# Chunked delta-rule attention, SoLU MLP and routed experts on one core: the chain to the first solve rearranged

### Which function is being tuned?

```python
k_n = k / (np.linalg.norm(k, axis=-1, keepdims=True) + 1e-06)
for t in range(S):                                   # 768 steps, 2 x 8 heads of 48
    y[:, :, t] = einsum('bhd,bhde->bhe', q_t, state)
    v_old = einsum('bhde,bhd->bhe', state, k_n_t)
    state += beta_t * outer(k_n_t, v_t - v_old)
x = y rows of 384
h = x @ w_in; solu = h * softmax(h); x = layernorm(solu) * g_ln @ w_out
out = gate * expert(x)     # 8 experts, argmax of x @ w_gate, relu(x @ w1) @ w2, float32
```

### What was edited?

- The clearing of PSUM is two operations of four banks; the first grams wait for the first only.
- `odd_blocks`/`systems` of group 0 copy the odd blocks bank by bank, two copies of 32x256 per engine as soon as half of the grams are there (`k_half`), two at the end.
- The epsilon and the square of the norms are made by two ScalarE operations behind the square root; VectorE keeps the transpose, the reciprocal and the product.
- `T1u` is stored with the unit innermost.
- The copy of the rows in `TT64` for group 0 is shared: VectorE takes one block, ScalarE the other; the clearing too is shared by GpSimd and VectorE.
- `between`, `lower_block` and the copies behind them go in two halves of 16 units; the first solve waits for the first half of the joined factor, the next for the second.
- On VectorE, `mask_first` and `systems(1)` now stand behind `lower_block(0)`; on ScalarE, `cross_blocks(1)` and `roots(1)` do.

```diff
 def odd_blocks(g):                                   # ScalarE
-    act.wait_ge(kk, 4 * (g + 1))
-    for c in range(1 if g == 0 else 2):
-        b = block(2 * c + 1)
-        last = act.activation(grams_at(g)[b, :, 0:BL], grams_at(g)[b, :, BL:CH], ACT.Copy)
+    if g == 0:
+        b = block(1)
+        for i in range(2):
+            if i:
+                act.wait_ge(kk, 4)
+            else:
+                act.wait_ge(k_half, 4)
+            for par in range(2):
+                o = bank_of_grams(2 * par + i)
+                last = act.activation(o[b, :, 0:BL], o[b, :, BL:CH], ACT.Copy)
...
-    act.activation(nq[:], flat[:, 0:BL * BL:BL + 1], ACT.Sqrt).then_inc(root_done, 1)
+    act.activation(nq[:], flat[:, 0:BL * BL:BL + 1], ACT.Sqrt).then_inc(root_step, 1)
...
+    act.activation(nq2[:], nq[:], ACT.Square, bias=tiny[:]).then_inc(root_done, 1)
+    act.activation(nq1[:], nq[:], ACT.Identity, bias=tiny[:]).then_inc(root_done, 1)
...
-    for c in range(2):                               # lower_rows
+    for c in range(1 if g == 0 else 0, 2):
...
-    act.wait_ge(m1, 2 * (g + 1))                     # between
-    act.activation(M1s, blocks_at, ACT.Copy, scale=-1.0).then_inc(e_m1, 1)
+    o = slice(NU // 2 * h, NU // 2 * (h + 1))
+    act.wait_ge(m1, 4 * g + 2 * h + 2)
+    act.activation(M1s[:, o], blocks_at[:, o], ACT.Copy, scale=-1.0).then_inc(e_m1, 1)
...
 def lower_block(g):
-    act.wait_ge(pp, 2 * (g + 1))
-    act.activation(TT64[block(0), :, 1], blocks_at[block(0)], ACT.Copy).then_inc(e_tt, 1)
+    for h in range(2):
+        act.wait_ge(pp, 4 * g + 2 * h + 2)
+        act.activation(joined_in(TT64[block(0)], h), blocks_of(block(0), h), ACT.Copy).then_inc(e_tt, 1)
...
 odd_blocks(1)                                        # ScalarE's order
+between(0, 0)
 lower_rows(0)
-between(0)
+between(0, 1)
+lower_block(0)
+cross_blocks(1)
 roots(1)
-cross_blocks(1)
-lower_block(0)
...
-    dve.wait_ge(root_done, g + 1)                    # VectorE, scales
-    link(dve.tensor_scalar(nq[:], nq[:], 1e-6, None, ALU.add))
-    link(dve.transpose(nr[:], nq[:]))
-    link(dve.tensor_tensor(nq2[:], nq[:], nq[:], ALU.mult))
+    dve.wait_ge(root_done, 2 * g + 1)
     link(dve.reciprocal(nq2[:], nq2[:]))
+    dve.wait_ge(root_done, 2 * g + 2)
+    link(dve.transpose(nr[:], nq1[:]))
...
-    dve.transpose(T1u[:].rearrange("p u j -> p j u"), Ts.rearrange("p i j -> p j i")).then_inc(t_ready, 1)
+    dve.transpose(T1u[:], Ts.rearrange("p i j -> p j i")).then_inc(t_ready, 1)
...
-dve.memset(PS[:, :, :], 0.0).then_inc(ps_clear, 1)
+for k in range(2):
+    dve.memset(PS[:, 4 * k:4 * k + 4, :], 0.0).then_inc(ps_clear, 1)
...
 place_rows(0)                                        # VectorE's order
+dve.wait_ge(td_ready, 1)
+dve.tensor_copy(TT64[block(1), :, 1], TT64[block(1), :, 0]).then_inc(d_tb, 1)
 scale_v(0)
+dve.wait_ge(e_tb, 1)
+dve.memset(TT64[block(3), :, 0], 0.0).then_inc(z_tt, 1)
+lower_block(0)
+systems(1)
 mask_first()
-systems(1)
-lower_block(0)
 dve.wait_ge(w_hi, 1)
 dve.tensor_tensor(w_out_l[:], w_raw, w_out_h[:].bitcast(F32), ALU.subtract).then_inc(w_lo, 1)
...
-    for u in range(NU):                              # TensorE, between
-        for c in range(2):
-            a, b = block(2 * c), block(2 * c + 1)
-            last = pe.matmul(blocks_at[b, u], GX[g % 2][a, u], T1u[a, u], start=True, stop=True)
-            if u == NU - 1:
-                last.then_inc(m1, 1)
+    for h in range(2):
+        for v, u in half_units(h):
+            for c in range(2):
+                a, b = block(2 * c), block(2 * c + 1)
+                last = pe.matmul(blocks_at[b, v], GX[g % 2][a, u], T1u[a, :, u], start=True, stop=True)
+                if v % (NU // 2) == NU // 2 - 1:
+                    last.then_inc(m1, 1)
...
-    pe.wait_ge(e_tt, g + 1)                          # TensorE, attention
-    pe.wait_ge(d_tt, g + 1)
-    pe.wait_ge(z_tt, g + 1)
+    pe.wait_ge(e_tt, 2 * g + 1)
+    pe.wait_ge(d_tt, 2 * g + 1)
+    pe.wait_ge(z_tt, 2 * (g + 1))
...
     solve(g, 1)
+    pe.wait_ge(e_tt, 2 * g + 2)
+    pe.wait_ge(d_tt, 2 * g + 2)
     solve(g, 0)
...
 pe.wait_ge(ps_clear, 1)
 grams(0)
+pe.wait_ge(ps_clear, 2)
 scores(0)
```

More of the change, by code:

```diff
@@ L84, in build @@
         bound = sb("bound", [P, CT + 1])
+        tiny = sb("tiny", [P, 1])
         tokn = sb("tokn", [P, NT])
@@ L121, in build @@
         passed = sem("passed")
-        r_var, r_std, r_sub, r_exp, r_hot, r_cnt, slots_ready, r_pick, e_lg, r_sum, r_total, exact = sems("r_var r_std r_sub r_exp r_hot r_cnt slots_ready r_pick e_lg r_sum r_total exact")
+        r_var, r_std, r_sub, r_exp, r_hot, r_cnt, slots_ready, r_pick, e_lg, r_sum, r_total, exact, k_half, d_tb, root_step = sems("r_var r_std r_sub r_exp r_hot r_cnt slots_ready r_pick e_lg r_sum r_total exact k_half d_tb root_step")
         ld_w1 = [sem(f"ld_w1_{i}") for i in range(2)]; ld_w2 = [sem(f"ld_w2_{i}") for i in range(2)]
@@ L154, in build @@
         Tm = sa("Tm", [P, BL * BL])
-        T1u = sa("T1u", [P, NU, BL])
+        T1u = sa("T1u", [P, BL, NU])
         QG = sa("QG", [P, max(HP * P + 2 * B * NP * D, KF * RW)])
@@ L191, in build @@
         rowst = s1("rowst", [P, 2, DM])
-        nq = s1("nq", [P, BL]); nq2 = s1("nq2", [P, BL]); gamT = s1("gamT", [P, BL]); nr = s1("nr", [P, BL])
+        nq = s1("nq", [P, BL]); nq2 = s1("nq2", [P, BL]); nq1 = s1("nq1", [P, BL]); gamT = s1("gamT", [P, BL]); nr = s1("nr", [P, BL])
         mx = s1("mx", [P, NI]); stat = s1("stat", [P, NI, 2]); mean = s1("mean", [P, NI])
@@ L215, in grams_at, with bank_of_grams @@
             return PS[:, first:first + 4, :].rearrange("p k (u j) -> p (k u) j", j=CH)
+        def bank_of_grams(k):
+            return PS[:, k, :].rearrange("p (u j) -> p u j", j=CH)
         def scores_at(g, par):
@@ L221, in build, with half_units, joined_in, blocks_of @@
         blocks_at = PS[:, 0:2, :].rearrange("p k (u j) -> p (k u) j", j=BL)
+        def half_units(h):
+            for r in range(2):
+                for m in range(NU // 4):
+                    yield NU // 2 * h + NU // 4 * r + m, NU // 2 * r + NU // 4 * h + m
+        def joined_in(half_at, h):
+            return half_at.rearrange("p (r h m) s i -> p r h m s i", r=2, h=2)[:, :, h, :, 1]
+        def blocks_of(rows, h):
+            return blocks_at[rows, NU // 2 * h:NU // 2 * (h + 1)].rearrange("p (r m) j -> p r m j", r=2)
         def solved(n):
@@ L710, in _ @@
                 pool.affine_select(out=later_c[:], in_=ones[:, 0:CH], compare_op=ALU.is_gt, fill=0.0, base=0, pattern=[[1, CH]], channel_multiplier=-1).then_inc(const_ready, 1)
+                pool.memset(tiny[:], 1e-6).then_inc(const_ready, 1)
                 pool.memset(zero[:], 0.0).then_inc(zero_ready, 1)
@@ L720, in clear_t @@
                 def clear_t(g):
-                    pool.wait_ge(e_tb, g + 1)
-                    for c in range(2):
-                        last = pool.memset(TT64[block(2 * c + 1), :, 0], 0.0)
-                    last.then_inc(z_tt, 1)
+                    if g == 0:
+                        pool.wait_ge(d_tb, 1)
+                    for c in range(1 if g == 0 else 2):
+                        if g:
+                            pool.wait_ge(e_tb, 2 * g + c)
+                        pool.memset(TT64[block(2 * c + 1), :, 0], 0.0).then_inc(z_tt, 1)
                 def strictly_lower(g):
@@ L731, in strictly_lower @@
                         pool.wait_ge(td_ready, g)
-                        pool.wait_ge(z_tt, g)
+                        pool.wait_ge(z_tt, 2 * g)
                     pool.affine_select(out=Ts, in_=As[:], compare_op=ALU.is_gt, fill=0.0, base=0, pattern=[[1, BL], [-1, BL]], channel_multiplier=0).then_inc(below, 1)
@@ L749, in odd_blocks @@
                 def odd_blocks(g):
-                    act.wait_ge(kk, 4 * (g + 1))
-                    for c in range(1 if g == 0 else 2):
-                        b = block(2 * c + 1)
-                        last = act.activation(grams_at(g)[b, :, 0:BL], grams_at(g)[b, :, BL:CH], ACT.Copy)
+                    if g == 0:
+                        b = block(1)
[7 more added lines that the diff above has]
+                                last = act.activation(o[b, :, 0:BL], o[b, :, BL:CH], ACT.Copy)
+                    else:
+                        act.wait_ge(kk, 4 * (g + 1))
+                        for c in range(2):
+                            b = block(2 * c + 1)
+                            last = act.activation(grams_at(g)[b, :, 0:BL], grams_at(g)[b, :, BL:CH], ACT.Copy)
                     last.then_inc(a_od, 1)
@@ L761, in roots @@
                         act.wait_ge(low_ready, g)
-                    act.activation(nq[:], flat[:, 0:BL * BL:BL + 1], ACT.Sqrt).then_inc(root_done, 1)
+                    act.activation(nq[:], flat[:, 0:BL * BL:BL + 1], ACT.Sqrt).then_inc(root_step, 1)
+                    if g == 0:
+                        act.wait_ge(const_ready, 6)
+                    act.wait_ge(root_step, g + 1)
```

(71 more changed lines are left out.)

### What does the profiler show before the change?

How to read it: one execution, slowest core, us unless ns; L and a number is a source line. 1 busy time by engine, 2 the same in 40 slices (tenths; PEclk the granted TensorE clock), 3 DMA queues, 4 the chain that set the end, 5 groups by cost and what they waited for, 6 DMA issues and landing times.

```text
span 442.9 us, 13384 instructions
## 1 busy us (share of the span) xinstructions
PE 396.9 (90%) x5617; PEld 378.2 (85%) x5618; DVE 312.6 (71%) x612; ACT 222.0 (50%) x393; POOL 67.0 (15%) x79
## 2 busy tenths in 40 slices
PE   3378789799999989999999998799999999999992
PEld 3377779789999878999887998799999999999992
DVE  6999698578957968874517987585876876646660
ACT  2437341636841226662214953285686775547650
POOL 3100200000020000010020002413243333311111
PEclk9999999799999989999999996889999999999997
DMA  6996001179300329101046921127458368180000
GB/s 151 329 222 163 3 3 35 43 143 285 109 21 21 70 69 197 44 21 40 4 87 206 387 89 38 38 58 273 156 206 314 105 244 293 64 302 21 21 8 25
DMA packets 27878, 54.37 MB, mean 123 GB/s; under 512 B 4468, under 2 KB 21424, under 8 KB 27344
## 3 DMA queue, kind: packets, MB, share of 16 engines
q1 hardware_dynamic: 23648, 48.04, 35.9%
q0 software_dynamic: 3136, 4.73, 3.5%
q10 hardware_dynamic: 1040, 0.79, 0.7%
HBM read 44.30 MB, written 9.44 MB: 121 GB/s over the span
## 4 chain that ended last, share of the span: by engine, by line
PE 76%; DVE 13%; issue 4%; ACT 1%; another core or an unknown queue 1%; SPq 1%; DMA 0%; POOL 0%; POOLq 0%; DVEq 0%
PE PS L542 10%; PE PS L544 10%; PE PS L543 10%; PE PS L1509 10%; PE PS L1554 4%; PE PS L1564 3%; PE PS L1555 3%; PE PS L1438 3%; PE PS L1424 3%; PE PS L1395 2%; PE PS L1372 2%; PE PS L1412 2%; PE PS L1521 2%; PE PS L1382 2%; PE PS L1346 2%
## 5 line engine op out<-in xcount | busy, mean ns | idle before, releaser
L542 PE MATMUL PS<-xTh,w1h 128*128 128x224 f32 (+3 forms) x198 | 57.4, 290 | 3.4 <-DVE xTl L429 3.1
L543 PE MATMUL PS<-xTl,w1h 128*128 128x224 f32 (+3 forms) x198 | 56.8, 287 | 0.0
L544 PE MATMUL PS<-xTh,w1l 128*128 128x224 f32 (+3 forms) x198 | 56.8, 287 | 0.0
L1509 PE MATMUL PS<-w_in_h,mlpT 128*128 128x512 f32 x144 | 47.5, 403 | 0.2 <-DMA mlpT<-yT 0.2
L542 PE MATMUL PS<-w2h,hTh 128*128 128x384 f32 x136 | 46.0, 339 | 0.0
L544 PE MATMUL PS<-w2h,hTl 128*128 128x384 f32 x136 | 45.5, 335 | 0.0
L543 PE MATMUL PS<-w2l,hTh 128*128 128x384 f32 x136 | 45.4, 334 | 0.0
L451 DVE SCALAR_TENSOR_TENSOR hTl<-PS,hTh 128x384 fp32r<-128x384 f32 x64 | 35.3, 551 | 11.4 <-ACT hTh L349 7.4
L542 PEld LDWEIGHTS PS<-xTh,w1h 128*128 128x128 f32 x198 | 39.3, 198 | 4.3 <-issue 3.6
L349 ACT ACTIVATE hTh<-PS 128x384 fp32r<-128x384 f32 x64 | 31.7, 496 | 17.8 <-PE PS L544 13.1
L543 PEld LDWEIGHTS PS<-xTl,w1h 128*128 128x128 f32 x198 | 39.3, 199 | 0.0
(11 more groups left out here) (190 smaller groups left out, 917.8 us busy)
## 6 DMA issues: line engine op xcount, KB each, us to landing
w1r<-w SPq DMA_DIRECT2D x8, 1536.0 KB, 6.4
w2r<-w SPq DMA_DIRECT2D x8, 1536.0 KB
KP<-kv SPq DMA_DIRECT2D x3, 1536.0 KB, 12.9
mlpT<-yT SPq DMA_DIRECT2D x12, 288.0 KB, 4.2
QT<-qt SPq DMA_DIRECT2D x6, 384.0 KB, 6.3
out<-zero SPq DMA_DIRECT2D x12, 192.0 KB, 4.0
x<-rowst SPq DMA_DIRECT2D x12, 192.0 KB, 1.9
XE<-w_out_t SPq DMA_DIRECT2D x1, 1536.0 KB, 6.6
```

The lines of the kernel that those rows point to most:

```text
L542: pe.matmul(out_ap, lhs[0], rhs[0], start=first, stop=False)
L543: pe.matmul(out_ap, lhs[0], rhs[1], start=False, stop=False)
L544: return pe.matmul(out_ap, lhs[1], rhs[0], start=False, stop=final)
L1509: last = pe.matmul(PS[:, h_bank(n) + s, :], mlpT[:, n, x, c, :], w[:, c, o], start=(c == 0 and j == 0), stop=(c == KD - 1 and j == 2))
```

### What were the times without the change?

| | |
|---|---|
| median of 3 runs | 442.87 us (437.68 to 444.5) |
| profiled execution, its own time | 444.68 us |
| span of the profiled execution | 442.9 us |
| mean granted TensorE clock | 0.963 |
| TensorE matmul busy | 396.9 us (90%) |
| VectorE busy | 312.6 us (71%) |
| ScalarE busy | 222.0 us (50%) |
| chain that ended last, by engine | PE 76%, DVE 13%, issue 4% |

### What happened to the run time?

| | before | changed |
|---|---|---|
| median of 10 runs | 442.45 us (437.68 to 445.1) | 450.98 us (447.09 to 453.77) |
| profiled execution, its own time | 444.68 us | 450.91 us |
| its span | 442.9 us | 449.1 us |
| TensorE matmul busy | 396.9 us | 403.9 us |
| mean granted TensorE clock | 0.963 | 0.952 |

The ratios in this document leave slow runs out, so they can differ from the ratio of the medians beside them by up to a per cent.

The account below looks back on a forecast made before the run. VectorE's chain of waits was taken to bound the first 58 us; joined blocks some 3 us sooner, 3.5 us given back, 0.4 us less in scales, perhaps 0.5 us more against extra copies costing about as much: 441.7 us, range 437 to 445.

Parts of the forecast that it names:

- little of it shows: Later groups, beside the MLP: the same work runs where TensorE is busy, so little of the change shows.
- the gain: VectorE before the joining products: epsilon (1.05 us) moved, T1u transpose 2.15 against 1.24 us, halved copies; about 2.8 us.
- The second cost: VectorE behind the joined block: mask and transpose stand before the 3.42 us split TensorE awaits; 3.5 us on the path.
- The joined blocks: First group: joining products start about 1.5 us sooner, halves hide two waits; joined blocks come some 3 us sooner.
- 0 to 1 us sooner: First solution: after 3.5 us given back and 0.4 us less in the next scales, it comes 0 to 1 us sooner.
- The first grams: Start of the kernel: cleared half of PSUM ready 1.7 us sooner, keys limit it; first grams gain about 0.9 us.
- where I had 1.5: First group: the joining products start about 1.5 us sooner, as TensorE cannot take all of VectorE's 2.8 us.
- two waits of 1.2 us: Around the second product of the first joining: the halves hide two waits of about 1.2 us each.
- The way to the other side: Joining products: the instruction load (1.5 us) grows or keys come late, 3.5 us paid in full and more; 446 us.

Follow-up runs that it names:

- the step of 16 bytes: The changed kernel with T1u stored in groups of four units, read 16 bytes apart; one run, 452.93 us (before 442.72).
- the one of 132: The changed kernel with T1u padded to 33 units in a row, read 132 bytes apart; one run, 450.65 us (before 442.72).

### Why was the prediction wrong?

I forecast 441.7 us, no change; it was 450.98 us, above the range.

**The main cause.** The new storing of T1u makes the joining products read their moving operand (32 numbers of one unit) with a step of 128 bytes instead of adjacent. In the second and third group 128 such products take 3.80 instead of 2.21 us, and in the changed kernel the granted clock falls to half behind both, which slows the MLP's products by another 1.5 and 1.0 us. The two joinings so lose 3.1 and 2.6 us, 5.7 of the 6.2 us between the two traces. With the storing of T1u alone put back the changed kernel took 443.86 instead of 450.98 us; with that storing as the only change the kernel before took 448.39 instead of 441.77 us; and the changed kernel with VectorE's old order took 446.33 us with the new storing of T1u and 440.42 us with the old. So by the medians 5.9 to 7.1 us of the loss of some 9 us are due to it; each pair rests on a few runs, and by the ratios to the kernel before it is 0.9 to 2.3%, or 4 to 10 us.

**The step that failed.** The prediction looked at T1u only where VectorE writes it: "the transpose into T1u took 2.15 us, against 1.24 us for the transpose of the same size that writes unit-innermost". It did not ask who reads T1u, and put the later groups aside as places where "little of it shows", since that work lies beside the MLP. But the joining products are TensorE's own work in the middle of an MLP that keeps TensorE busy throughout (24.86 of 25 us): there the 1.6 us more of each joining were paid in full. And the gain hardly came either: the transpose took 1.98 us although it now writes unit-innermost. The row used as its price, the transpose of the grams, reads PSUM where this one reads SBUF, so it was no twin; which of their differences makes it faster was not tried.

The Trainium skill, page "SBUF — State Buffer", section "Door 1: The DMA port swizzle", says that SBUF is read in lines of 16 bytes and that an access needs at least two hits on a line to run at full rate; by that rule the new reading would have been expected to be slow, and the traces agree: 2.21 us with adjacent numbers, 3.80 to 4.01 us with steps of 16 bytes and more. The page names four float32 as the step that is free; the step of 16 bytes cost as much as the one of 132, so for this operand a step of that size is not free.

**The second cost, seen but too small.** I forecast that the mask and the transpose behind the joined block put 3.5 us back on the path and eat the gain. That was right in kind: with VectorE's old order alone put back, the first gate (the first products that read the solution) started at 55.7 instead of 60.2 us. The whole time was then 446.33 instead of 450.98 us by the medians, but 1.0214 after 1.0224 by the ratios, so its share in the loss is not settled. Two sizes were off. The joined blocks were to come about 3 us sooner; their first half did, as the first solve started 3.0 us sooner, but VectorE, which has the mask and the split of the weights to do behind the last copy, ended that copy only 1.9 us sooner, at 49.2 instead of 51.1 us. And the moved operations met GpSimd: its selection of the lower part ran beside the mask and the split of the weights, taking 3.24 instead of 1.27 us, while the split took 4.47 instead of 3.42 us and the mask kept its 2.25 us; with the old order the two fell back to 1.27 and 3.43 us. So the first gate came 2.0 us later than before, where I had 0 to 1 us sooner for the solution ahead of it. Behind the wait of 6.11 us its products took 3.24 instead of 1.75 us, at a granted clock of 0.78 from 60 to 70 us; the kernel before lost about as much to the low clock in the products behind its gate (0.83 in the same 10 us).
The Trainium skill ("SBUF — State Buffer", section "Who interferes with whom") states that a VectorE operation with two SBUF inputs contends with a GpSimd operation that reads SBUF; both the mask and the split are of that kind, and the trace agrees.

**The first grams.** I gave 0.9 us for clearing PSUM in halves. They started at 5.41 instead of 5.28 us: the profile names the load of the keys as what released them. The half was cleared at 3.1 us, but the keys, issued at 0.8 to 1.3 us, came no sooner (with the median of 4.2 us that I had read they land at 5.0 us or later, so 0.9 us was too much from the start), and their second half came later than the products needed it, so the first grams ended 0.7 us later than before. The joining products started 0.7 us sooner where I had 1.5. Two sums were loose as well, without deciding anything: 1.5 us and two waits of 1.2 us are 3.9 us and not 3, and 0 to 1 us off the 442.87 us of before gives 441.9 to 442.9 us and not 441.7.

**The way to the other side** that I named, a longer interruption of the joining products by the loading of instructions, with 446 us at the end, did not matter: the gap in the first joining products was 1.64 us after 1.52 us, and the changed kernel with T1u's storing and VectorE's order both put back had 2.94 us there and still took 440.42 us. The profile books this gap as "issue"; that it is a loading of instructions was not shown.

**Undone together,** the storing of T1u and VectorE's order bring the changed kernel to 440.42 us, ratio 0.9984 (0.9926 to 1.0042) of the kernel before. That is 10.6 us less by the medians, the whole loss; the halves, shared copies and ScalarE's square leave no gain that can be told from the spread, although in that trace the MLP of the first group starts 4.9 us sooner (82.06 against 87.00 us). In these two traces 3.7 us of it are left at the joining of the third group and 3.1 us at the end. But single traces scatter by as much: with the storing of T1u as the only change to the kernel before, the MLP of the first group started at 84.13 us, 2.9 us sooner than in the trace before.

### What carries over to other kernels?

When a change turns a buffer round so that its writer is faster, price its readers first: a TensorE product whose moving operand does not lie together took 1.7 to 1.8 times as long in the later groups here, at every step tried (16, 128 and 132 bytes). A stage that lies "beside" another stage is only free on the engines that idle there; TensorE's own small products within a TensorE-bound MLP are paid in full, and about twice (3.1 instead of 1.6 us) when the granted clock falls behind them. And an operation moved behind the critical one to "clear the way" should not land ahead of the next critical one, as the mask did here, ahead of the split of the weights and the first solution: the first gate came 2.0 us later although the solve ahead of it started 3.0 us sooner.

### What did the runs show of the hardware beyond that?

- Of the ten joinings of groups 2 and 3 that read with a step (five kernels), nine were followed at once by about 3.5 us of half the granted clock; of the six with adjacent reading (three kernels) none was. The rows show no gap of TensorE in the joining products themselves in either. That the slow products bring the low clock is thus borne out by the kernels with the one part changed; what of them does it was not tried.
- In the first group the step costs next to nothing: 84 of the joining products take 2.58 us with it, 83 took 2.45 us before. Both are slow there, 29 to 31 ns each against 17 ns in the later groups, although the column of the granted clock shows 1.00 for that stretch. The second round of small products, whose storing is unchanged, is slow there too: 3.62 us for 128 in the kernel before, against 2.21 us later. What slows the first group was left open; it means that a cost of this kind hardly shows in the first group.
- The median of the kernel before moved between 441.77 and 442.87 us from one set of runs to the next, and its single runs spread from 435 to 446 us. The intervals of the kernels with four runs are 1.2 to 1.6% to either side, so effects below some 5 us in the whole time can only be read from the traces here.
